# An order of its own for the first pair of heads: transposes, scores, maxima and copies

### What does this kernel compute?

```python
q_assign = np.argmax(np.einsum('bhsd,hcd->bhsc', q_n, c_n), axis=-1)
k_assign = np.argmax(np.einsum('bhsd,hcd->bhsc', k_n, c_n), axis=-1)
mask = q_assign[:, :, :, None] == k_assign[:, :, None, :]
scores = np.where(mask, scale * np.matmul(q, k.transpose(0, 1, 3, 2)), -1000000000.0)
attn = np.exp(scores - np.max(scores, axis=-1, keepdims=True))
attn = attn / (np.sum(attn, axis=-1, keepdims=True) + 1e-09)
x = np.matmul(attn, v)            # to (1536, 512)
h = x @ w_in;  g = np.maximum(h, 0.0) + np.log1p(np.exp(-np.abs(h)));  x = g @ w_out
h = x @ m_in;  g = P(h) / (Q(h) + 1e-6);                               out = g @ m_out
```

### Which lines change?

In the first pair only: TensorE issues a block's first transposes ahead of its scores; VectorE's order becomes first maximum, guard and reciprocal, copy, second maximum, copy; ScalarE's becomes copy, exponential, copy, exponential. All other pairs keep their order.

```diff
 # ScalarE, att_block
                 exps(g, 2 * i)
                 if ahead and i == 0 and not first:
                     copy_scores(g + 1)
+                if first and two >= 0:
+                    copy_turned(g, two)
                 exps(g, 2 * i + 1)
-                if not (first and two < 0):
+                if not first:
                     copy_turned(g, two)
 # VectorE, att_block
                 one, two = 2 * i - LAG, 2 * i - LAG + 1
-                if not (first and i == 0):
+                if not first:
                     guard(g, i - 1)
                     inverse(g, i - 1)
                 row_max(g, 2 * i)
+                if first and i > 0:
+                    guard(g, i - 1)
+                    inverse(g, i - 1)
+                if first and one >= 0:
+                    copy_turned(g, one)
                 row_max(g, 2 * i + 1)
-                if not (first and one < 0):
+                if not first:
                     copy_turned(g, one)
 # TensorE, att_block
                 one, two = 2 * i - LAG, 2 * i - LAG + 1
+                if first and one >= 0:
+                    turn(g, one)
                 if scoring:
                     scores(g, 2 * i)
                     scores(g, 2 * i + 1)
                 if not scoring and i < 2:
                     early_product(2 * i)
-                if not (first and one < 0) and (scoring or one < 0):
+                if not first and (scoring or one < 0):
                     turn(g, one)
```

### Where does the old version spend its time?

How to read it: one execution, slowest core, us unless ns; L and a number is a source line. 1 busy time by engine, 2 the same in 40 slices (tenths; PEclk the granted TensorE clock), 3 DMA queues, 4 the chain that set the end, 5 groups by cost and what they waited for, 6 DMA issues and landing times.

```text
span 773.9 us, 11785 instructions
## 1 busy us (share of the span) xinstructions
PE 758.8 (98%) x3776; PEld 594.3 (77%) x3776; DVE 516.7 (67%) x880; ACT 459.7 (59%) x826; POOL 261.4 (34%) x271
## 2 busy tenths in 40 slices
PE   5899999999999999999999999999999999999997
PEld 3777677777766888888888888888888888888886
DVE  6888888898765533343334444698777877787775
ACT  4888887888865232333233323376666666666663
POOL 2655655555554930000001444442222222222222
PEclk9999999999999999999999999999999999999999
DMA  8756746755511310000000223200000100010001
GB/s 214 189 124 165 192 107 161 190 145 128 137 43 65 111 39 1 1 1 0 1 0 27 95 95 95 82 15 0 1 1 0 55 1 0 1 54 0 0 0 54
DMA packets 24401, 50.17 MB, mean 65 GB/s; under 512 B 3920, under 2 KB 5968, under 8 KB 24368
## 3 DMA queue, kind: packets, MB, share of 16 engines
q1 hardware_dynamic: 24368, 49.76, 24.2%
HBM read 26.25 MB, written 3.15 MB: 38 GB/s over the span
## 4 chain that ended last, share of the span: by engine, by line
PE 96%; DVE 3%; DMA 1%; ACT 0%; issue 0%; SPq 0%; DVEq 0%
PE bank_s L1170 34%; PE bank_o L1077 17%; PE bank_t L1077 17%; PE bank_o L1050 9%; PE bank_t L1032 8%; PE bank_s L1008 8%; DVE neg_max L751 1%; PE bank_o L984 1%; DMA raw_k<-in_kT 1%; PE bank_o L1001 0%; PE bank_s L1077 0%; DVE probsT L771 0%; DVE q_lo L720 0%; PE bank_o L992 0%; DVE stage L943 0%
## 5 line engine op out<-in xcount | busy, mean ns | idle before, releaser
L459 POOL TENSOR_TENSOR g_lo<-el_q,g_hi 128x512 fp32r<-128x512 f32 x48 | 62.5, 1303 | 198.9 <-ACT g_hi L653 198.9
L393 POOL TENSOR_SCALAR probs<-probs,row_inv 128x768 f32<-128x768 f32 x96 | 85.9, 908 | 85.1 <-DVE row_inv L764 85.1
L520 ACT ACTIVATE probs<-bank_s,neg_max 128x768 f32<-128x768 f32 x96 | 85.8, 899 | 5.3 <-DVE neg_max L751 5.0
L751 DVE TENSOR_REDUCE neg_max<-bank_s 128x1 f32<-128x768 f32 x96 | 87.3, 950 | 0.5 <-PE bank_s L1008 0.5
L1032 PEld LDWEIGHTS bank_t<-ident,probs 128*128 128x128 f32 x576 | 66.1, 141 | 24.6 <-POOL probs L393 13.0
L1032 PE MATMUL bank_t<-ident,probs 128*128 128x128 f32 x576 | 82.2, 278 | 2.0 <-DVE probsT L771 1.3
L439 POOL TENSOR_TENSOR win_lo<-stage,win_hi 128x512 fp32r<-128x512 f32 x16 | 21.1, 1322 | 184.4 <-DVE win_hi L875 184.4
L1008 PE MATMUL bank_s<-k_op,q_op 80*128 80x384 f32 (+1 forms) x384 | 81.0, 353 | 1.9 <-ACT probs L520 1.4
L1170 PE MATMUL bank_s<-g_hi,wout_lo 128*128 128x512 f32 x192 | 76.1, 396 | 0.0
L1077 PE MATMUL bank_o<-x_hi,win_lo 128*128 (+1 forms) x192 | 75.7, 394 | 0.0
L1170 PE MATMUL bank_s<-g_lo,wout_hi 128*128 128x512 f32 x192 | 75.6, 394 | 0.0
(11 more groups left out here) (133 smaller groups left out, 1481.5 us busy)
## 6 DMA issues: line engine op xcount, KB each, us to landing
stage<-in_w SPq DMA_DIRECT2D x32, 256.0 KB, 2.7
stage<-in_m SPq DMA_DIRECT2D x32, 256.0 KB, 2.6
k_op<-k_hi SPq DMA_DIRECT2D x32, 192.0 KB, 3.2
q_op<-q_hi SPq DMA_DIRECT2D x16, 384.0 KB, 4.5
k_op<-k_lo SPq DMA_DIRECT2D x16, 192.0 KB, 4.9
q_op<-q_lo SPq DMA_DIRECT2D x16, 192.0 KB, 5.0
v_sb<-in_v SPq DMA_DIRECT2D x16, 192.0 KB, 2.4
out<-stage SPq DMA_DIRECT2D x12, 256.0 KB, 2.2
```

The source lines that it names most:

```text
L393: pool.tensor_scalar(probs[:, t % 4], probs[:, t % 4], row_inv[:, t % 4:t % 4 + 1], 1.0, ALU.mult, ALU.mult).then_inc(normed, 1)
L459: pool.tensor_tensor(g_lo[:, f % NG], el_q[:, f % 4], g_hi[:, f % NG].bitcast(F32), ALU.subtract).then_inc(r_ready, 1)
L520: act.activation(probs[:, t % 4].rearrange("p (i n) -> p i n", i=2), bank_s[:, 2 * (t % 2):2 * (t % 2) + 2, 0:HALF], ACT.Exp, bias=neg_max ...
L751: dve.tensor_reduce(neg_max[:, t % 4:t % 4 + 1], bank_s[:, 2 * (t % 2):2 * (t % 2) + 2, 0:HALF], mybir.AxisListType.XY, ALU.max, negate=Tr ...
```

### How long did it take before?

| | |
|---|---|
| time, median of 3 runs | 776.57 us (775.85 to 776.65) |
| profiled execution | 775.97 us, its span 773.9 us |
| busy share: TensorE, VectorE, ScalarE, GpSimd | 98%, 67%, 59%, 34% |
| TensorE busy, 15 to 20 us | 3.61 of 5.00 us, granted clock 0.83 |
| 20 to 25 us | 4.21 of 5.00 us, granted clock 0.83 |
| 25 to 30 us | 4.53 of 5.00 us, granted clock 1.00 |
| 30 to 35 us | 4.28 of 5.00 us, granted clock 1.00 |
| 35 to 40 us, and 65 to 240 us | all of it, granted clock 1.00 |
| chain of work that ended last | TensorE 96%, VectorE 3% of the span |

### Did it help?

Change in run time: +1.2%.

The changed kernel takes 785.75 us (median of 4 runs, 784.6 to 786.5) against 776.34 us of the kernel before (4 runs): a ratio of 1.0119, 95% interval 1.0107 to 1.0132. It is 9.4 us slower; 781.0 was forecast, with 783.4 as the upper end. The profiled execution took 786.5 us, the slowest of the four.

What follows compares the result with a forecast made beforehand. In the first pair it took VectorE's work, not TensorE, to nearly make the 3.86 us period. Block delays of 1.1, 1.0, 1.6 and 1.2 less 0.5 gave about +4.4, from 776.6 to 781.0 us, range 778.7 to 783.4.

Steps and rivals of the forecast that it cites:

- TensorE passes on in full what the first pair loses: First pair: TensorE is not the bound there but is full from 35 us on, so any gain or loss carries through.
- the ring: First pair, block to next block: a closed loop of waits across TensorE, VectorE and GpSimd, 4.75, about 4.9 us with hand-overs, against 3.86.
- The scores' start to their maximum: First pair, TensorE: one tile's scores, taken as half of 1.66, 0.83 us.
- a wait of some 0.6 us for the second transposes: First pair before the change, VectorE: part of the 3.86 us period, besides maxima, copies, guard and reciprocal; some 0.6 us.
- the sum of the ring's cost, +4.4 us: First pair: the later starts of blocks 2 to 5 less what returns at block 5's end, about +4.4 us.
- block 2 later: First pair: block 2 starts about 1.1 us later, block 0's guard being behind a maximum and the clock still low.
- block 3 by 1.0: First pair: block 3 starts another 1.0 us later.
- block 4 by 1.6: First pair: block 4 starts about 1.6 us later, as the two q_lo subtractions stand before the last copy.
- block 5 by 1.2: First pair: block 5 starts another 1.2 us later.
- some 0.5 comes back: End of block 5, first pair: some 0.5 us is regained, since its first transposes are already done.
- The emptier TensorE may also lose clock, which would add: TensorE, emptier after the change: may lose clock, adding to the time; no size given.

### Why the direction and the cause were right and the size was not

**The cause.** In the changed first pair the work of successive blocks forms a closed ring: VectorE's first maximum, guard and reciprocal, GpSimd's scaling, the block's second transposes, VectorE's copy, the next block's first transposes, its scores, the next maximum. The blocks' spacing is this ring's length and no longer VectorE's work. It went from 3.9 to 6.7 us (first maxima at 22.70 and 26.61 before, at 25.49 and 32.19 after). The ring needs two parts of the change. With the guard alone put back at the head of the block the kernel took 778.97 us, and with the scores alone put back ahead of the first transposes 780.4, against 785.75 with both and 776.3 to 776.5 before. The two partial kernels lose 2.4 and 3.9 us, together 6.3, and both parts at once lose 9.4. No run had VectorE's and ScalarE's alternation without either part, so what that costs by itself stays open.

**Right: TensorE passes on in full what the first pair loses.** The first maximum of the second pair comes 10.45 us later and the span ends 10.6 us later; from 50 us on TensorE is fully busy.

**Right: a slower pair, from the ring.** The forecast summed the ring to 4.9 us at full clock. With TensorE's waits filled by unused transposes, which kept the granted clock at 1.00 in the profiled execution, it measured 5.11: maximum to guard 0.88, guard to scaling 0.45, scaling to transposes 0.96, those to the copy 0.91, copy to the next scores 0.92, scores to the maximum 0.99. The scores' start to their maximum was taken as half of eight matmuls, 0.83, and that was 0.16 short; the rest of the miss is hand-overs. One reading of the old spacing of 3.86 us was wrong, though nothing was summed from it: it was to hold a wait of some 0.6 us for the second transposes. In the block it was taken from VectorE doesn't wait; the time goes to the q_lo subtractions. Timeline of the kernel before:

```profile
28.79 1.02 DVE L720 SCALAR_TENSOR_TENSOR q_lo<-probsT,q_hi 128x384 fp32r<-128x384 f32 x2
```

The blocks on either side, without these subtractions, have a wait of 0.64 us there.

**Wrong: the sum of the ring's cost, +4.4 us.** At full clock the run with filled waits shows +6.1 us up to the second pair (44.58 against 38.46) and +6.9 us in the time. Term by term, forecast and measured: block 2 later by 1.1 and 1.3; block 3 by 1.0 and 1.2; block 4 by 1.6 and 1.9; block 5 by 1.2 and 1.45. The largest miss is the end: "some 0.5 comes back" was +0.25 instead. The forecast looked only at TensorE's order there. But ScalarE's second exponential of block 5 now stands behind its copy of tile "two", and VectorE's next guard and the next pair's second scores both wait for it: with filled waits that copy starts at 42.87, the exponential at 43.26, the guard, after a wait of 0.52 put down to ScalarE, at 44.27, and the scores, after one of 0.42, at 44.29. This is read from the trace; no run put ScalarE's order alone back. The remaining 0.8 between 6.1 and 6.9 isn't accounted for. TensorE slips by 0.64 of it in the fifth pair of that profiled execution, which has one wait of 0.34 us for ScalarE: the cluster scores made in that pair start 6.24 us later than before (128.11 against 121.87), those of the sixth 6.88 (156.23 against 149.35). The changed kernel's profiled execution has no such slip (10.59 later, then 10.49), so it is not seen to belong to the change.

**Wrong: the clock was named but given no size.** "The emptier TensorE may also lose clock, which would add" had no term in the sum. The changed kernel spent about 17 us at half clock (1.2 GHz) in the first pair, against 3.4 before. At half clock the ring itself grows, since three of its members are TensorE's: six transposes until the copy 1.58 instead of 0.91 us, copy until the next scores 1.17 instead of 0.92, scores until their maximum 1.66 instead of 0.99. That is 6.70 instead of 5.11. Filling TensorE's waits with 48 unused transposes brought the clock back and the time from 785.75 to 783.39 us, so the half clock costs 2.4 us by the medians; by the next pair's first maximum in the two profiled executions it is 4.3 (48.91 against 44.58). The executions of the change differ in it, with granted clocks of 0.989 to 0.993 over the span and times of 786.5 to 784.6, so the price is a matter of 2 to 4 us.

The clock fell before the ring had gone round once. The changed kernel in stretches of 1 us, where the clock falls and where it comes back:

```profile
20.00:21.00 1.00, 0.00 (x0) 0.00 (x0) 1.00 (x3) 0.77 (x2) 0.89 (x2) 0.61 0.51 134
...
33.00:34.00 1.00, 1.00 (x5) 0.58 (x3) 0.96 (x5) 0.81 (x2) 0.47 (x1) 0.57 0.93 184
```

These means put the fall at about 20.2 us, in a wait of 1.43 us and after one of 1.80, and the return at about 33.9. The kernel before also fell to half clock, at about 18.3, but only for 3.4 us; with the scores alone put back it was 3.4 us too, with the guard alone put back 6.8. So what came with the closed ring is that the clock stayed low for 13.6 us and fell again, from about 40.7 to 44.1. Of the 4.3 us, 1.5 are there at block 2 already, ahead of the ring's first turn (25.49 against 23.98).

The Trainium skill, page "TensorE: Matmul & The Clock Gate", section "HAM oscillation — how this bites in real kernels", describes a like case in another kernel: after each burst of matmuls comes a wait for DMA, longer than any in the first pair here, and the next burst starts throttled. The traces agree that waits cost the clock: with them filled it stayed at 1.00, with them open it was 0.50 from 25 to 30 us. Here the waits were short: the longest of TensorE in the first pair of the changed kernel is put at 1.8 us.

**Why the alternation didn't pay.** It was to bring VectorE's first copy between the two maxima, so that no transposes wait behind both. That copy is early indeed, but it wasn't on the ring any more. With the guard at the head of the block, where the scaling is off the ring, the new order still gives blocks of 4.09 to 4.12 us against 3.65 to 3.91 before, because the next scores now wait behind transposes that wait for VectorE's last copy: in that kernel such a wait is 0.71 us, and ends at 32.07, with the scores at 32.37. That is a reading of the trace; the alternation was not run alone.

In short: 9.4 us slower; by the times about 6.9 of it is the ring with its two ends at full clock and about 2.4 the half clock that TensorE's waits brought on, and by the profiled executions, up to the second pair, 6.1 and 4.3.

### What carries over to other kernels?

When an order is changed on several engines at once, write down for each engine what stands ahead of what, and look for a loop from one block to the next across all of them; its length, not any engine's work, is then the spacing. Two moves can close it together and cost more than the sum of what each costs without the other (here 9.4 us against 2.4 and 3.9, each beside the alternation). If it leaves TensorE waiting in every block, sum the ring a second time with its transposes and matmuls at half clock, and put that into the range; and follow the last block into the first one of the next stage on every engine, not only on the one that bounds it.

### What did the runs show of the hardware that was not expected?

TensorE kept half clock from about 20 to 34 us although it was counted busy for 3.89, 3.92 and 4.55 of each 5 us, with no wait above 1.05 us from 21.1 to 34 us. With the waits filled it was busy 4.51, 4.35 and 4.17 of 5 us in the same stretches and stayed at full clock. So the busy share of a stretch does not tell the two apart; at half clock the same work simply looks busier (eight matmuls of the scores take 2.91 us there and 1.66 at full clock). Before the change it held full clock from 25 to 35 us at 4.53 and 4.28 of 5 us. And adding work to the waiting engine made the kernel faster, by 2.4 us.
